# Seven block products instead of eight in a dense layer: Strassen's method over 256 tokens, and two SBUF buffers merged

## Chip, cores, metric

The kernel runs on one core of a Trainium2 chip. The time is the device time of one launch, in microseconds. Lower is better.

## What is computed

Three stages follow one another. A recurrent attention writes a row of 384 values for each of 3072 tokens. A routed layer sends each row to one of 8 experts (384 to 1024 to 384) and scales it by its gate. A dense layer (384 to 2048 to 384, with an ELU between) takes the rows of the second stage. The change is in the dense layer and in how its weights get ready.

```python
x = np.ascontiguousarray(attn_out.transpose(0, 2, 1, 3)).reshape(B * S, H * D)
x = _moe_ref(x=x, **moe_kwargs)       # for each expert: gate * (relu(x @ w1[e]) @ w2[e])

def _moe2_ref(x, w_in, w_out):        # x 3072 x 384, w_in 384 x 2048, w_out 2048 x 384
    h = x @ w_in
    g = np.where(h > 0.0, h, alpha * (np.exp(np.minimum(h, 0.0)) - 1.0))   # alpha = 1.0
    return (g @ w_out).astype(np.float32)
```

## The kernel before

Every large product is done in two f16 halves. A matrix is split into a high part and a low part, and three matmuls (high by high, high by low, low by high) are added up in PSUM. 

**Attention and routing.** `attention` runs first (lines below 850). `route` then turns the rows, takes the logits, and computes each token's place in the order sorted by expert. The first weights are staged meanwhile.

**Weights.** The class `Weights` brings each expert's weights and an eighth of the dense weights from HBM in nine pieces (j = 0 to 8) through three staging slots. Pieces 0 to 2 are w1, 3 to 6 are w2, 7 is two tiles of `w_in` and 8 is two tiles of `w_out`. SyncE issues the loads (L914), each of which waits until the piece three before it is split. ScalarE writes the high part (L920) and VectorE the low part (L935); `pieces_with` says after which tile of the hidden layer they do it. In the group of expert e they split the pieces of expert e+1: piece m with tile m, and piece 8 with piece 7 at the end.

**Experts.** In `experts`, `group` handles the first 352 rows of an expert, and a loop around `tail` handles the rest in steps of 64. For each of 8 hidden tiles TensorE does 9 matmuls of 352 columns (L1403), and two tiles later 9 more (L1414). ScalarE reads the hidden tile twice (L1486, L1487) and VectorE subtracts (L1543). At the group's end ScalarE and VectorE first split pieces 7 and 8, and then take the three output banks (L1499, L1556). The tail's matmuls have 64 columns (L1442, L1452), and its output matmuls wait for `t_lo` (L1563).

**Dense.** `dense` goes over 6 blocks of 512 tokens (two of them and the last written out, three in a loop). A block has 16 hidden tiles f. `hidden` does 9 matmuls of 512 columns (L1621), `output` then 12 matmuls of 384 columns (L1638) that add tile f to four banks, one for each 128 tokens. `hidden` runs two tiles ahead. Between them ScalarE copies h out of PSUM (L1677), VectorE takes min(h, 0) (L1706), ScalarE the exponential (L1679), VectorE forms g (L1709), ScalarE its high part (L1687) and VectorE the low part (L1716). The four output banks are taken by ScalarE (three, L1693) and VectorE (one, L1721) once a block; TensorE's first output matmul of the next block waits for both. GpSimd sends each 128 rows to their places by an indirect DMA (L1736).

**Buffers.** `rows_or_y` holds first the sorted rows of the attention (f32), later the experts' outputs `y_t` (two f16 halves). `xs_t` holds the sorted, turned rows that the experts read.

## Time and profile before

| | |
|---|---|
| median of 3 runs | 969.1 us (968.0 to 969.57) |
| the profiled execution's own time | 969.15 us |
| its span, first to last instruction | 967.2 us |
| granted TensorE clock, mean | 0.981 of 2.4 GHz |
| TensorE matmul busy | 882.9 us, 91% |
| TensorE weight loads busy | 601.4 us, 62% |
| VectorE busy | 570.6 us, 59% |
| ScalarE busy | 563.5 us, 58% |
| GpSimd busy | 265.7 us, 27% |

Attention takes the first 298 us, routing runs to about 342 us, the experts to 581.65 us, and the dense layer from there to the end. The profile calls TensorE's matmuls PE, its weight loads PEld, VectorE DVE, ScalarE ACT, GpSimd POOL, and SyncE's queue SPq. The busy time of a matmul row counts its whole latency, and matmuls overlap; what one costs in a stream is the distance between two starts.

### The profile page before, as it was taken

The page shows a single profiled execution, that of the slowest core. Times are in us where ns is not written, and L with a number is a line of the kernel's source. Part 1 is how long each engine was busy: PE and PEld are TensorE (multiplying, and loading weights), DVE is VectorE, ACT ScalarE, POOL GpSimd, SP SyncE. Part 2 cuts the span into 40 slices and gives each one's busy share as a digit, 9 for nine tenths or more (in the row PEclk, how much of TensorE's full clock was granted, in tenths as well). Part 3 has the DMA queues.
Part 4 walks back from the last instruction along what each step waited for, and adds up shares of the span by engine and source line. Part 5 has one row for each costly group of instructions (what it writes and reads, how often), then busy time and mean ns, then how long its engine had stood idle before and what let it go on. Part 6 is the DMA issues. An engine that isn't in the chain of part 4 may idle for free.

```text
span 967.2 us, 27558 instructions
## 1 busy us (share of the span) xinstructions
PE 882.9 (91%) x11625; PEld 601.4 (62%) x11625; DVE 570.6 (59%) x985; ACT 563.5 (58%) x1072; POOL 265.7 (27%) x329
## 2 busy tenths in 40 slices
PE   2899989998887479999999999999999999999995
PEld 2688878887875256666777774555555555555553
DVE  7778777777766777665566324444444444444442
ACT  3677777777875547666666434454454454544542
POOL 6577766766643374000000000001010010100101
PEclk9999999999998779999999999999999999999998
DMA  8145544444213366544455000000000000000000
GB/s 322 26 136 154 142 129 128 136 129 125 73 25 103 100 207 197 161 137 150 144 152 157 22 2 1 1 4 30 1 34 1 1 33 0 33 0 0 34 1 33
DMA packets 38687, 78.81 MB, mean 81 GB/s; under 512 B 4392, under 2 KB 27056, under 8 KB 38576
## 3 DMA queue, kind: packets, MB, share of 16 engines
q1 hardware_dynamic: 35504, 67.76, 23.2%
q0 software_dynamic: 3072, 9.44, 2.9%
q8 instruction: 86, 1.41, 0.6%
q14 instruction: 25, 0.20, 0.1%
HBM read 67.74 MB, written 9.44 MB: 80 GB/s over the span
## 4 chain that ended last, share of the span: by engine, by line
PE 57%; POOL 3%; ACT 3%; DVE 3%; issue 2%; DMA 0%; DVEq 0%; ACTq 0%; POOLq 0%
PE bank L1638 18%; PE bank L1621 18%; PE bank L1403 8%; PE bank L1414 8%; POOL rows_or_y L943 3%; PE bank L1452 2%; PE bank L1442 1%; ACT o_rows L1693 1%; DVE in_lane L1260 1%; PE bank L1088 1%; DMA rows_or_y<-x_rows,perm 0%; PE bank L1102 0%; DVE t_lo L1563 0%; POOL out L1736 0%; ACT t_hi L1505 0%
## 5 line engine op out<-in xcount | busy, mean ns | idle before, releaser
L1621 PE MATMUL bank<-rows_or_y,wd 128*128 128x512 f16 (+1 forms) x864 | 201.7, 379 | 1.3 <-DVE rows_or_y L1566 1.3
L1638 PE MATMUL bank<-wd,gd_hi 128*128 128x384 f16 x768 | 187.4, 326 | 1.3 <-DVE gd_lo L1716 0.7
L1736 POOL DMA_INDIRECT out<-o_rows,dest x24 | 25.5, 1062 | 550.9 <-POOLq L1745 497.4
L1621 PEld LDWEIGHTS bank<-rows_or_y,wd 128*128 128x128 f16 x864 | 84.4, 98 | 93.3 <-DVE rows_or_y L1566 1.4
L1638 PE MATMUL bank<-wd,gd_lo 128*128 128x384 f16 x384 | 125.2, 326 | 0.0
L1638 PEld LDWEIGHTS bank<-wd,gd_hi 128*128 128x128 f16 x768 | 74.6, 98 | 62.7 <-DVE gd_lo L1716 3.5
L694 DVE CAST_PREDICATED merge<-pair_mask,bankA 128x512 f16<-128x512 uint16 x120 | 85.1, 709 | 38.1 <-PE bankA L397 37.5
L1709 DVE SCALAR_TENSOR_TENSOR gd<-hd_exp,hd 128x512 f32<-128x512 f32 x96 | 66.5, 693 | 66.8 <-ACT hd_exp L1679 66.8
L1716 DVE SCALAR_TENSOR_TENSOR gd_lo<-gd,gd_hi 128x512 f16<-128x512 f32 x96 | 66.5, 692 | 64.4 <-ACT gd_hi L1687 64.4
L1687 ACT ACTIVATE gd_hi<-gd 128x512 f16<-128x512 f32 x96 | 60.5, 630 | 69.1 <-DVE gd L1709 69.0
L1677 ACT ACTIVATE hd<-bank 128x512 f32<-128x512 f32 x96 | 57.2, 596 | 70.6 <-PE bank L1621 70.5
L1403 PE MATMUL bank<-xs_t,we 128*128 x576 | 95.7, 315 | 1.5 <-DVE xs_t L1521 1.4
L1414 PE MATMUL bank<-h_hi,we 128*128 128x352 f16 x384 | 93.9, 313 | 0.0
L1679 ACT ACTIVATE hd_exp<-hd_neg 128x512 f32<-128x512 f32 x96 | 60.4, 629 | 47.9 <-DVE hd_neg L1706 47.9
L574 ACT CAST y_inv<-bankA 128x512 f16<-128x512 f32 x120 | 70.8, 590 | 22.2 <-PE bankA L419 20.4
L1706 DVE TENSOR_SCALAR hd_neg<-hd 128x512 f32<-128x512 f32 x96 | 41.0, 427 | 65.7 <-ACT hd L1677 65.6
L570 ACT CAST x_inv<-bankA 128x512 f16<-128x512 f32 x96 | 56.3, 587 | 39.6 <-PE bankA L408 39.3
L1403 PEld LDWEIGHTS bank<-xs_t,we 128*128 128x128 f16 x576 | 56.4, 98 | 30.8 <-issue 2.1
L935 DVE SCALAR_TENSOR_TENSOR we<-stage,we 128x768 f16<-128x768 f32 (+1 forms) x51 | 54.9, 1077 | 9.1 <-ACT we L920 9.1
L1414 PE MATMUL bank<-h_lo,we 128*128 128x352 f16 x192 | 60.0, 312 | 0.0
L1543 DVE TENSOR_TENSOR h_lo<-h,h_hi 128x352 f16<-128x352 f32 x64 | 33.5, 523 | 44.1 <-ACT h L1487 44.1
L397 PE MATMUL bankA<-x_inv,bt_hi 128*128 128x64 f16 x960 | 49.4, 194 | 9.1 <-DVE merge L694 2.9
(221 smaller groups left out, 1614.0 us busy)
## 6 DMA issues: line engine op xcount, KB each, us to landing
kq_t<-in_kq_rows SPq DMA_DIRECT2D x24, 512.0 KB, 4.1
stage<-in_moe_w SPq DMA_DIRECT2D x24, 512.0 KB, 3.8
stage<-in_moe_w SPq DMA_DIRECT2D x32, 384.0 KB, 3.6
k_tok<-in_k_pad SPq DMA_DIRECT2D x24, 384.0 KB, 4.4
k_norm<-in_k_tok SPq DMA_DIRECT2D x24, 192.0 KB, 4.6
v_in<-in_v_tok SPq DMA_DIRECT2D x24, 192.0 KB, 4.3
x_rows<-rows_or_y SPq DMA_DIRECT2D x48, 96.0 KB, 3.8
stage<-in_moe_w_in SPq DMA_DIRECT2D x8, 384.0 KB, 3.6
```

What stands on the lines that cost most here:

```text
L570: nc.scalar.copy(half_cols(x_inv[:, it.b], i, False), as_blocks(x_bank[:, :], i)).then_inc(s_x[i], 1)
L574: nc.scalar.copy(half_cols(y_inv[:, it.b], i, True), as_blocks(y_bank[:, :], i)).then_inc(s_yv[i], 1)
L694: nc.vector.copy_predicated(half_cols(merge[:, i], i, False), pair_mask[:, i, :].rearrange("p (n b) -> p n b", b=2 << i).unsqueeze(1) .to_ ...
L1403: last = nc.tensor.matmul(h_bank[m % 2][:, 0:GROUP], we1[:, par, a, c, P * m:P * m + P], xs[b][:, c, :], start=c == a == b == 0, stop=c == ...
L1414: last = nc.tensor.matmul(y_bank[c][:, 0:GROUP], we2[:, par, a, m, P * c:P * c + P], (h_lo if b else h_hi)[:, m % 4, :], start=m == a == b ...
L1621: last = nc.tensor.matmul(h_bank[f % 4][:, :], wd1[:, a, c, P * f:P * f + P], y_t[:, b, c, bass.ds(blk * NB, NB)], start=c == a == b == 0, ...
L1638: last = nc.tensor.matmul(o_bank[s][:, 0:DM], (g_lo if a else g_hi)[:, f % 4, P * s:P * s + P], wd2[:, b, f, :], start=f == a == b == 0, s ...
L1677: nc.scalar.activation(h[:, f % 4], h_bank[f % 4][:, :], ACT.Copy, scale=1 / SC / SC).then_inc(s_h, 1)
L1679: nc.scalar.activation(h_exp[:, f % 4], h_neg[:, f % 4], ACT.Exp).then_inc(s_exp, 1)
L1687: nc.scalar.activation(g_hi[:, f % 4], g_32[:, f % 4], ACT.Copy, scale=SC).then_inc(s_gh, 1)
L1709: nc.vector.scalar_tensor_tensor(out=g_32[:, f % 4], in0=h_exp[:, f % 4], scalar=-1.0, in1=h[:, f % 4], op0=ALU.add, op1=ALU.max).then_inc ...
L1716: nc.vector.scalar_tensor_tensor(out=g_lo[:, f % 4], in0=g_32[:, f % 4], scalar=SC, in1=g_hi[:, f % 4], op0=ALU.mult, op1=ALU.subtract).th ...
```

## The change

**Dense.** A block is now 256 tokens, and there are 12 of them. The hidden tiles are taken in pairs, 8 pairs a block. `hidden` does 18 matmuls of 256 columns into one bank. The second layer sees a pair as a 2 by 2 block matrix: two halves of 128 tokens by two hidden tiles, times two hidden tiles by two halves of 192 output columns. Strassen's method (in Winograd's form) needs seven products for it in place of eight. Each is three matmuls of 192 columns, so a pair takes 21. Four sums of g are formed by VectorE for each pair, and four sums of `w_out` once. Each product adds up over the 8 pairs in a half bank of its own, and at the end of a block the four quarters of the output come out of them: ScalarE takes the first (`take_first`), and VectorE does seven steps (`combine`). ScalarE now takes min(h, 0) as a Relu with a negative scale, so it has five operations a pair, and VectorE has seven. `hidden` runs four pairs ahead, in the last block up to six.

**Weight sums.** GpSimd makes four sums of each staged `w_out` piece (`add`), ScalarE and VectorE split them (`sums_high`, `sums_low`). Pieces 7 and 8 of expert e are now split at the end of expert e's own group (before: in the group ahead of it), with the sums behind them.

**Buffers.** `wd2` has grown by 7/4 and shares its memory with the sorted rows of the attention (`rows_or_wd`). The experts' outputs now share one buffer, `x_or_y`, with the sorted rows that the experts read, which lie 416 columns further on; the routing uses its start for its own turned rows. Some semaphores are merged.

The core of the diff follows. From `hidden` of the dense layer on, the removed lines are left out.

```diff
@@ class Weights @@
+    def turn(self, e, j):
+        if j < 7:
+            return j if e == 0 else NPC * e + j - 2
+        return NPC * e + j + 7 if e < E_N - 1 else NPC * e + j
...
-                [self.wd2[:, a, 2 * e:2 * e + 2, :] for a in range(2)])
+        return (slot[:, 0:3 * HD].rearrange("p (k d) -> p k d", k=3),
+                [self.wd2[:, e, a, 0:3, :] for a in range(2)])
...
+        if j == 8:
+            eng.wait_ge(self.s_sl, e + 1)
...
+    def add(self, pool, e):
+        self.staged(pool, e, 8)
+        need(pool, self.s_sl, e)
+        b = self.slot(e, 8)[:, 0:4 * HD].rearrange("p (k d) -> p k d", k=4)
+        t = self.sums
+        for k, x, y in ((0, b[:, 3], b[:, 2]), (2, b[:, 1], b[:, 3]), (1, b[:, 1], t[:, 0]), (3, b[:, 0], t[:, 1])):
+            if k in (1, 3):
+                pool.wait_ge(self.s_sum, 4 * e + k)
+            self.nc.gpsimd.tensor_tensor(t[:, k], x, y, ALU.subtract).then_inc(self.s_sum, 1)
+    def sums_high(self, act, e):
+        act.wait_ge(self.s_sum, 4 * e + 4)
+        self.nc.scalar.activation(self.wd2[:, e, 0, 3:7, :], self.sums[:], ACT.Copy, scale=SC).then_inc(self.s_sh, 1)
+    def sums_low(self, dve, e):
+        dve.wait_ge(self.s_sh, e + 1)
+        self.nc.vector.scalar_tensor_tensor(out=self.wd2[:, e, 1, 3:7, :], in0=self.sums[:], scalar=SC,
+                                            in1=self.wd2[:, e, 0, 3:7, :], op0=ALU.mult,
+                                            op1=ALU.subtract).then_inc(self.s_sl, 1)
@@ route @@
-        for j in range(NPC):
-            weights.load(sp, 0, j)
+        for j in range(7):
+            weights.load(sp, 0, j, (0, j - NSLOT) if j >= NSLOT else None)
...
-        weights.high(act, 0, 7)
-        weights.high(act, 0, 8)
@@ experts @@
     def pieces_with(e, m):
-        return [] if e == E_N else [m] if m < FC - 1 else [m, NPC - 1]
+        if m < FC - 1:
+            return [(e + 1, m)] if e + 1 < E_N else []
+        return [(e, 7), (e, 8)]
-        for q in range(NPC, E_N * NPC):
-            weights.load(sp, q // NPC, q % NPC)
+        order = [(0, j) for j in range(7)] + [pair for e in range(E_N) for m in range(FC) for pair in pieces_with(e, m)]
+        for q in range(7, len(order)):
+            weights.load(sp, *order[q], order[q - NSLOT])
     def gpsimd(pool):
         for t in range(AHEAD, NT):
             gather(nc, pool, pers, x_rows, t)
         nc.gpsimd.memset(x_t[:, :, :, NTOK:COLS], 0.0).then_inc(s_pad, 1)
+        for e in range(E_N):
+            weights.add(pool, e)
...
-                for j in pieces_with(e + 1, m):
-                    weights.high(act, e + 1, j)
+                for pair in pieces_with(e, m):
+                    weights.high(act, *pair)
+            weights.sums_high(act, e)
...
-        weights.low(dve, 0, 7)
-        weights.low(dve, 0, 8)
...
-                for j in pieces_with(e + 1, m):
-                    weights.low(dve, e + 1, j)
+                for pair in pieces_with(e, m):
+                    weights.low(dve, *pair)
+            weights.sums_low(dve, e)
@@ dense @@
-    NB = 4 * P
+    NB = 2 * P
-    LAG = 2
+    PAIRS = FC2 // 2
+    LAG = 4
+    FINAL_LAG = 6
+    RING = PAIRS
...
+    g_sum = sb("gd_sums", [P, 2, 5, P])
+    g_hi = sb("gd_hi", [P, RING, 7, P], F16)
+    g_lo = sb("gd_lo", [P, RING, 7, P], F16)
+    A12, A22, A11, S3, S1, S2, S4 = range(7)
+    B21, B22, B11, T1, T2, T3, T4 = range(7)
+    PRODUCTS = [(A11, B11, 0, 0), (A12, B21, 0, 1), (A22, T4, 1, 0),
+                (S3, T3, 2, 1), (S1, T1, 1, 1), (S2, T2, 2, 0), (S4, B22, 3, 0)]
+    FREE_AFTER = {0: 2, 1: 6, 2: 3, 3: 7}
+    STARTS = {0: 0, 1: 2, 2: 3, 3: 6}
+    STOPS = {0: 1, 1: 4, 2: 5, 3: 6}
...
     def tensor(pe):
+        def hidden(blk, p):
+            k = blk * PAIRS + p
+            need(pe, s_h, 2 * k - 6)
+            for j in range(2):
+                f = 2 * p + j
+                for c in range(DC):
+                    for a, b in ((0, 0), (0, 1), (1, 0)):
+                        last = nc.tensor.matmul(h_bank[p % 4][:, NB * j:NB * j + NB], wd1[:, a, c, P * f:P * f + P],
+                                                y_t[:, b, c, bass.ds(blk * NB, NB)], start=c == a == b == 0,
+                                                stop=c == DC - 1 and a == 1)
+            last.then_inc(s_hp, 1)
+        def output(blk, p):
+            k = blk * PAIRS + p
+            for i, (left, right, to, half) in enumerate(PRODUCTS):
+                if i in (0, 3):
+                    pe.wait_ge(s_gl, 2 * k + (1 if i == 0 else 2))
+                if p == 0 and i == STARTS[to] and follows(blk):
+                    if to == 0:
+                        pe.wait_ge(s_of, blk)
+                    pe.wait_ge(s_oc, 7 * blk - 7 + FREE_AFTER[to])
                 for a, b in ((0, 0), (0, 1), (1, 0)):
+                    last = nc.tensor.matmul(o_bank[to][:, HD * half:HD * half + HD], (g_lo if a else g_hi)[:, p, left, :],
+                                            wd2[:, p, b, right, :], start=p == a == b == 0 and i == STARTS[to],
+                                            stop=p == PAIRS - 1 and a == 1 and i == STOPS[to], skip_group_check=True)
+            if p == PAIRS - 1:
                 last.then_inc(s_op, 1)
         pe.wait_ge(pers["s_tyl"], pe.snap(pers["done"][pe], min_val=1, max_val=E_N * TAILS) + 1)
+        weights.ready(pe, E_N - 1, 8)
+        for p in range(LAG):
+            hidden(0, p)
         def body(blk):
+            for p in range(PAIRS):
+                hidden(blk + (p + LAG) // PAIRS, (p + LAG) % PAIRS)
+                output(blk, p)
         def last_block(blk):
+            ahead = LAG
+            for p in range(PAIRS):
+                while ahead < min(PAIRS, FINAL_LAG + p + 1, LAG + 2 * p + 2):
+                    hidden(blk, ahead)
+                    ahead += 1
+                output(blk, p)
     def scalar(act):
+        def expand(blk, p):
+            k = blk * PAIRS + p
+            act.wait_ge(s_hp, k + 1)
+            nc.scalar.activation(h_neg[:, p % 2], h_bank[p % 4][:, :], ACT.Relu, scale=-1 / SC / SC).then_inc(s_h, 1)
+            need(act, s_g, 5 * k - 9)
+            nc.scalar.activation(h[:, p % 2], h_bank[p % 4][:, :], ACT.Copy, scale=1 / SC / SC).then_inc(s_h, 1)
+            act.wait_ge(s_h, 2 * k + 1)
+            nc.scalar.activation(h_exp[:, p % 2], h_neg[:, p % 2], ACT.Exp, scale=-1.0).then_inc(s_exp, 1)
+        def highs(blk, p):
+            k = blk * PAIRS + p
+            act.wait_ge(s_g, 5 * k + 1)
+            nc.scalar.activation(g_hi[:, p, 0:3], g_32[:, p % 2, 0:3], ACT.Copy, scale=SC).then_inc(s_gh, 1)
+            act.wait_ge(s_g, 5 * k + 5)
+            nc.scalar.activation(g_hi[:, p, 3:7], g_sum[:, p % 2, 1:5], ACT.Copy, scale=SC).then_inc(s_gh, 1)
+        def take_first(done):
+            act.wait_ge(s_op, done)
+            need(act, s_oc, 7 * done - 7)
+            nc.scalar.activation(first[:], o_bank[0][:, 0:HD], ACT.Copy, scale=1 / SC / SC).then_inc(s_of, 1)
         def body(blk):
+            for p in range(PAIRS):
+                expand(blk, p)
+                if p == LAG - 1 and follows(blk):
+                    take_first(blk)
+                if p or follows(blk):
+                    highs(blk if p else blk - 1, (p - 1) % PAIRS)
...
+        highs(BLOCKS - 1, PAIRS - 1)
+        take_first(BLOCKS)
     def vector(dve):
+        def values(blk, p):
+            k = blk * PAIRS + p
+            g, t = g_32[:, p % 2], g_sum[:, p % 2]
+            dve.wait_ge(s_exp, k + 1)
+            need(dve, s_gl, 2 * k - 2)
+            nc.vector.scalar_tensor_tensor(out=g.rearrange("p q n -> p (q n)"), in0=h_exp[:, p % 2], scalar=-1.0,
+                                           in1=h[:, p % 2], op0=ALU.add, op1=ALU.max).then_inc(s_g, 1)
+            dve.wait_ge(s_g, 5 * k + 1)
+            nc.vector.tensor_tensor(t[:, 0:2], g[:, 0:4:2], g[:, 1:4:2], ALU.subtract).then_inc(s_g, 1)
+            nc.vector.tensor_tensor(t[:, 2], g[:, 3], g[:, 1], ALU.add).then_inc(s_g, 1)
+            dve.wait_ge(s_g, 5 * k + 2)
+            nc.vector.tensor_tensor(t[:, 3], g[:, 1], t[:, 1], ALU.subtract).then_inc(s_g, 1)
+            nc.vector.tensor_tensor(t[:, 4], t[:, 0], t[:, 1], ALU.add).then_inc(s_g, 1)
+        def lows(blk, p):
+            k = blk * PAIRS + p
+            for i, (lo, src) in enumerate(((slice(0, 3), g_32[:, p % 2, 0:3]), (slice(3, 7), g_sum[:, p % 2, 1:5]))):
+                dve.wait_ge(s_gh, 2 * k + i + 1)
+                nc.vector.scalar_tensor_tensor(out=g_lo[:, p, lo], in0=src, scalar=SC, in1=g_hi[:, p, lo],
+                                               op0=ALU.mult, op1=ALU.subtract).then_inc(s_gl, 1)
+        def combine(done):
+            def step(n, to, bank, half, plus, after):
+                dve.wait_ge(s_oc, 7 * done - 7 + after) if after else None
+                nc.vector.scalar_tensor_tensor(out=to, in0=o_bank[bank][:, HD * half:HD * half + HD], scalar=1 / SC / SC,
+                                               in1=plus, op0=ALU.mult, op1=ALU.add).then_inc(s_oc, 1)
+            dve.wait_ge(s_of, done)
+            need(dve, s_out, (done - 1) * 32)
+            u = [upper[:, i] for i in range(3)]
+            step(1, u[0], 2, 0, first[:], 0)
+            step(2, o_rows[:, 0, 0:HD], 0, 1, first[:], 0)
+            step(3, u[1], 2, 1, u[0], 1)
+            step(4, u[2], 1, 1, u[0], 0)
+            step(5, o_rows[:, 1, HD:DM], 1, 1, u[1], 3)
+            step(6, o_rows[:, 1, 0:HD], 1, 0, u[1], 0)
+            step(7, o_rows[:, 0, HD:DM], 3, 0, u[2], 4)
         def body(blk):
+            for p in range(PAIRS):
+                if p == LAG - 1 and follows(blk):
+                    combine(blk)
+                values(blk, p)
+                if p or follows(blk):
+                    lows(blk if p else blk - 1, (p - 1) % PAIRS)
...
+        lows(BLOCKS - 1, PAIRS - 1)
+        combine(BLOCKS)
     def gpsimd(pool):
+        def send_block(done):
+            need(pool, s_out, (done - 1) * 32)
+            nc.gpsimd.tensor_copy(dest[:], perm[:, bass.ds(done * 2 - 2, 2)]).then_inc(s_place, 1)
+            pool.wait_ge(s_place, 2 * done - 1)
+            pool.wait_ge(s_oc, 7 * done)
+            pool.sem_inc(s_place, 1)
+            for s in range(2):
...
     def body(blk):
+            send_block(blk + 1)
...
+        send_block(BLOCKS)
+        pool.wait_ge(s_out, 32 * BLOCKS)
@@ build @@
-        rows_or_y = sb("rows_or_y", [P, DC * COLS])
+        rows_or_wd = sb("rows_or_wd", [P, E_N * 7 * HD])
         pers = {
+            "wd2": rows_or_wd[:, :].bitcast(F16).rearrange("p (e a k d) -> p e a k d", e=E_N, a=2, k=7),
+            "xrows": rows_or_wd[:, 7 * HD:7 * HD + NT * DM].rearrange("p (t w) -> p t w", t=NT),
...
-        pers["wd2"] = sb("wd2", [P, 2, FC2, DM], F16)
+        xy = sb("x_or_y", [P, 2, DC, SHIFT + COLS], F16)
+        pers["xy"], pers["y_t"], pers["x_t"] = xy, xy[:, :, :, 0:COLS], xy[:, :, :, SHIFT:SHIFT + COLS]
```

The instruction rows of both kernels show the order on each engine; `x` counts repeats of a row. TensorE, at the start of the second block of the dense layer, before (the last rows of `hidden`, then the first output tile):

```order
L1621 MATMUL bank<-rows_or_y,wd 128x512 [waits dense_h_ready]
L1621 MATMUL bank<-rows_or_y,wd 128x512 x8
L1638 MATMUL bank<-wd,gd_hi 128x384 [waits dense_g_low_ready,dense_out_rows_by_vector,dense_out_rows_by_scalar]
L1638 MATMUL bank<-wd,gd_hi 128x384
L1638 MATMUL bank<-wd,gd_lo 128x384
```

and now, inside the loop over blocks (`gd_hi` and `gd_lo` are the halves of g and of its sums, `rows_or_wd` holds `wd2`):

```order
L1683 MATMUL bank<-x_or_y,wd 128x256 x11
L1692 ISA
L1696 ISA [waits dense_first_product_read,dense_low_ready]
L1698 MATMUL bank<-rows_or_wd,gd_hi 128x192 [waits dense_out_steps]
L1698 MATMUL bank<-rows_or_wd,gd_hi 128x192
L1698 MATMUL bank<-rows_or_wd,gd_lo 128x192
L1698 MATMUL bank<-rows_or_wd,gd_hi 128x192 x2
L1698 MATMUL bank<-rows_or_wd,gd_lo 128x192
L1696 REGISTER_ALU
L1698 MATMUL bank<-rows_or_wd,gd_hi 128x192 [waits dense_out_steps]
```

One wait on stored rows has become four on steps of `combine`, the first ahead of product 1, the next ahead of product 3. VectorE, one hidden tile of the dense layer before:

```order
L1706 TENSOR_SCALAR hd_neg<-hd 128x512 [waits dense_h_ready]
L1709 SCALAR_TENSOR_TENSOR gd<-hd_exp,hd 128x512 [waits dense_exp_ready]
L1716 SCALAR_TENSOR_TENSOR gd_lo<-gd,gd_hi 128x512 [waits dense_g_high_ready]
```

and one pair now, which stands for the same number of elements:

```order
L1764 SCALAR_TENSOR_TENSOR gd<-hd_exp,hd 128x512 [waits dense_low_ready,dense_exp_ready]
L1767 TENSOR_TENSOR gd_sums<-gd 128x256 [waits dense_g_and_sums_steps]
L1768 TENSOR_TENSOR gd_sums<-gd 128x128
L1770 TENSOR_TENSOR gd_sums<-gd,gd_sums 128x128 [waits dense_g_and_sums_steps]
L1771 TENSOR_TENSOR gd_sums<-gd_sums 128x128
L1777 SCALAR_TENSOR_TENSOR gd_lo<-gd,gd_hi 128x384 [waits dense_high_ready]
L1777 SCALAR_TENSOR_TENSOR gd_lo<-gd_sums,gd_hi 128x512 [waits dense_high_ready]
```

Three operations have become seven. ScalarE at the end of an expert's group, before (pieces 7 and 8 of the dense weights, then the output banks and the tail):

```order
L920 ACTIVATE wd<-stage 128x3x256 [waits weights_staged1]
L920 ACTIVATE wd<-stage 128x768 [waits weights_staged2]
L1499 ISA [waits expert_out_in_psum]
L1499 ACTIVATE rows_or_y<-bank 128x352
```

and now:

```order
L942 ACTIVATE wd<-stage 128x3x256 [waits weights_staged2]
L942 ACTIVATE rows_or_wd<-stage 128x576 [waits weights_staged0]
L974 ACTIVATE rows_or_wd<-weight_sums 128x768 [waits weight_sums_steps]
L1544 ISA [waits expert_out_in_psum]
L1544 ACTIVATE x_or_y<-bank 128x352
```

One operation that waits for GpSimd has moved in ahead of the output banks; VectorE has its counterpart (L979) at the same place.

## Rows read from the trace of the kernel before

**Rows 1.** Stretch view, 700 to 940 us: window, length, busy times, clock, DMA.
```profile
700.00:940.00 240.00, 239.50 (x1290) 125.71 (x1289) 113.10 (x188) 118.69 (x197) 18.41 (x20) 1.00 0.04 14
```

**Rows 2.** Costliest groups of the page: count, busy us, mean ns, idle before.
```profile
L1621 PE MATMUL bank<-rows_or_y,wd 128*128 128x512 f16 (+1 forms) x864 | 201.7, 379 | 1.3 <-DVE rows_or_y L1566 1.3
L1638 PE MATMUL bank<-wd,gd_hi 128*128 128x384 f16 x768 | 187.4, 326 | 1.3 <-DVE gd_lo L1716 0.7
```

**Rows 3.** Timeline of TensorE, dense layer: start us, length us, line, count.
```profile
702.77 2.11 PE L1621 MATMUL bank<-rows_or_y,wd 128*128 128x512 f16 x9
704.71 0.49 PE L1638 MATMUL bank<-wd,gd_hi 128*128 128x384 f16 x2
...
706.66 2.10 PE L1621 MATMUL bank<-rows_or_y,wd 128*128 128x512 f16 x9
...
765.37 2.11 PE L1621 MATMUL bank<-rows_or_y,wd 128*128 x9
```

**Rows 4.** Timeline of TensorE in an expert's tail, outputs from first to last of 72.
```profile
541.55 0.19 PE L1452 MATMUL bank<-t_hi,we 128*128 128x64 f16 x1 [0.21 <-DVE t_lo L1563]
...
543.62 0.19 PE L1452 MATMUL bank<-t_hi,we 128*128 128x64 f16 x1
```

**Rows 5.** Groups of instructions: the weight loads of those matmuls.
```profile
L1452 PEld LDWEIGHTS bank<-t_hi,we 128*128 128x128 f16 x480 | 21.7, 98 | 3.3 <-issue 3.3
```

**Rows 6.** Groups of instructions: VectorE and ScalarE operations by size.
```profile
L1709 DVE SCALAR_TENSOR_TENSOR gd<-hd_exp,hd 128x512 f32<-128x512 f32 x96 | 66.5, 693 | 66.8 <-ACT hd_exp L1679 66.8
L1679 ACT ACTIVATE hd_exp<-hd_neg 128x512 f32<-128x512 f32 x96 | 60.4, 629 | 47.9 <-DVE hd_neg L1706 47.9
L1566 DVE SCALAR_TENSOR_TENSOR rows_or_y<-bank,rows_or_y 128x192 f32 x10 | 3.6, 360 | 22.3 <-ACT rows_or_y L1508 22.3
L1508 ACT ACTIVATE rows_or_y<-bank 128x192 f32 x10 | 3.3, 334 | 20.1 <-PE bank L1452 20.1
```

**Rows 7.** Timeline of VectorE in the routing: two operations that depend on each other.
```profile
321.29 0.29 DVE L1235 TENSOR_TENSOR shifted<-lg,mx 128x128 f32<-128x128 f32 x1
321.62 0.29 DVE L1236 SCALAR_TENSOR_TENSOR cand<-shifted,eidx 128x128 f32<-128x128 f32 x1
```

**Rows 8.** Timelines of SyncE's queue, VectorE and ScalarE, end of expert 1's group.
```profile
401.31 0.37 SPq L914 DMA_DIRECT2D stage<-in_moe_w_out  x1
403.02 0.96 DVE L935 SCALAR_TENSOR_TENSOR we<-stage,we 128x768 f16<-128x768 f32 x1 [0.20 <-ACT we L920]
...
404.83 1.58 ACT L920 ACTIVATE wd<-stage 128x768 f16<-128x768 f32 x2
405.71 1.83 DVE L935 SCALAR_TENSOR_TENSOR wd<-stage,wd 128x768 f16<-128x768 f32 x2 [0.20 <-ACT wd L920]
407.35 1.37 ACT L1499 ACTIVATE rows_or_y<-bank 128x352 f32 x3 [0.94 <-PE bank L1414]
409.94 0.43 DVE L1563 TENSOR_TENSOR t_lo<-t,t_hi 128x256 f16<-128x256 f32 x1 [0.51 <-ACT t L1506]
```

**Rows 9.** Loads of piece 8, 395 to 470 us: KB each, median us to landing.
```profile
stage<-in_moe_w_out SPq DMA_DIRECT2D x3, 384.0 KB, 3.2
```

**Rows 10.** Timeline of VectorE, end of expert 0's group.
```profile
382.46 1.38 DVE L1556 SCALAR_TENSOR_TENSOR rows_or_y<-bank,rows_or_y 128x352 f32 x3
```

**Rows 11.** Groups of instructions: GpSimd's two-input operations by size.
```profile
L283 POOL TENSOR_TENSOR k_sq<-k_norm 128x384 f32<-128x384 f32 x20 | 17.0, 848 | 5.6 <-DMA k_norm<-in_k_tok 4.5 <-DVE norm L653 1.1
L929 POOL TENSOR_TENSOR we<-stage,we 128x768 f16<-128x768 f32 x4 | 7.5, 1885 | 6.6 <-ACT stage L922 6.6
L293 POOL TENSOR_TENSOR norm<-norm,beta_t 128x32 f32<-128x32 f32 x5 | 1.3, 254 | 0.2
```

**Rows 12.** Program's end, chain and timeline: first send, last matmul, last send.
```profile
955.73 0.74 issue
956.47 0.98 POOL out L1736
...
957.69 0.33 PE L1638 MATMUL bank<-wd,gd_lo 128*128 128x384 f16 x1
...
960.28 0.96 POOL L1736 DMA_INDIRECT out<-o_rows,dest  x1 [0.30 <-issue]
```

226 lines of the change are left out of this document (65 added, 161 removed).

## The prediction, made before the change was run

> **What bounds the kernel now.** I read the stretch view first, for which engine is full in the dense layer and at what clock. From 700 to 940 us TensorE is busy for 239.50 of 240.00 us, VectorE for 113.10 and ScalarE for 118.69, and the granted clock is 1.00 of 2.4 GHz [rows 1]. The costliest groups show no idle time worth the name ahead of the two matmul lines [rows 2]. So the dense layer is a stream of matmuls, and it lasts as long as the matmuls are apart.
>
> The timeline gives that distance. Nine matmuls of 512 columns take 704.71 − 702.77 = 1.94 us, 0.2156 each; the twelve of 384 columns behind them take 706.66 − 704.71 = 1.95 us, 0.1625 each [rows 3]. At 2.4 GHz 512 and 384 columns are 0.2133 and 0.1600 us, so a matmul costs its columns and about 0.0025 us. That holds far below: 72 matmuls of 64 columns start from 541.55 to 543.62, 0.0292 each, against 0.0267 for the columns [rows 4]. A block of 16 tiles should take 16 × 3.89 = 62.29 us; it takes 765.37 − 702.77 = 62.60 [rows 3]. The 0.31 us is where TensorE waits for the output banks of the block before.
>
> **The matmuls.** The hidden part goes from 864 matmuls of 512 columns [rows 2] to 12 × 8 × 18 = 1728 of 256, at 0.1067 + 0.0025 = 0.1092 us. 188.7 against 186.3 us: +2.4. The output part goes from 1152 of 384 columns (768 with a high part of g as weights [rows 2], and half as many with a low part) to 12 × 8 × 21 = 2016 of 192, at 0.0825 us. 166.3 against 187.2 us: −20.9. Together −18.5 us, if the spacing law holds at 192 and 256. Both lie between 64 and 384 columns, which were both measured, so I give this 0.5 us either way.
>
> **Whether weights can be loaded that fast.** A weight load is shown with 98 ns [rows 5], more than the 82.5 ns that I allow a matmul of 192 columns. But those very loads belong to the matmuls that follow each other every 29 ns [rows 4], so 98 ns is a latency that overlaps. The Trainium skill speaks against this change here: TensorE: Matmul & The Clock Gate, section "LDWEIGHTS (loading the stationary operand)", gives 128 columns 107 ns, and "Back-to-back issue gap" says that spacing is set by both instructions. By that rule (an estimate) the output part would take 2016 × 0.107 = 215.7 us, not 166.3; the 29 ns above do not agree.
>
> **VectorE and ScalarE in a pair.** A pair has as many elements as a tile had, but more operations. VectorE: g 0.69 (512 elements), one sum of 256 and three of 128 elements, low parts of 384 and 512. 128 elements take 0.29 and 512 take 0.69 [rows 6, 7], so 256 about 0.43 and 384 about 0.56. 0.69 + 0.43 + 3 × 0.29 + 0.56 + 0.69 = 3.24 us. Operations in a row overlap: two of 768 elements take 1.83, one alone 0.96, so 0.09 is saved at each [rows 8]; only where one needs the other's result is there a gap of 0.04 (321.29 + 0.29 to 321.62 [rows 7]). With five overlaps and two gaps a pair takes 2.9 us. ScalarE: five operations of at most 512 elements, 0.63 each [rows 6]: 3.15 us, less with overlap. A pair of matmuls lasts 18 × 0.1092 + 21 × 0.0825 = 3.70 us. Both fit, VectorE with 0.8 us to spare; TensorE's four pairs of lead cover the chain of six operations. The Relu in place of VectorE's minimum is in that sum, and costs nothing more.
>
> **The end of a block.** Behind the last matmul (its latency is 0.33, so its result comes some 0.3 us after the stream has gone on) ScalarE needs 0.33 for 192 elements [rows 6], and VectorE takes seven steps of 0.36, the next starting some 0.28 later. Step 6, for which product 3 waits, ends after 0.3 + 0.33 + 5 × 0.28 + 0.36 = 2.4 us, plus hand-overs, with the register work that now stands ahead of these waits, 0.3. TensorE gets there after one hidden pair and two products, 1.96 + 6 × 0.0825 = 2.46 us. So it stalls 0.3 us, at 11 boundaries: +3.3 us. From below nothing (all steps overlap, no hand-over), from above 0.9 each (no overlap: 5 × 0.12 more), 9.9. I take 0.3, since the overlap has a row. What goes: five stalls of 0.31 and the wait of 0.7 at the last tile [rows 2, 3]: −2.3 us. In the last block six pairs of lead take its place: after the last hidden pair VectorE still has less than three pairs, 8.7 us, and TensorE seven outputs of 1.73, 12.1 us.
>
> VectorE is also held up by `combine` for about 2.3 us a block, 0.3 a pair. 2.9 + 0.3 = 3.2 is still under 3.70.
>
> **The end of the program.** Before, from the last matmul's start to the span's end: 967.2 − 957.69 = 9.5 us, with the last of four sends at 960.28, 2.6 us behind that start, and 6.9 us from there to the end [rows 12]. Now both sends wait for all of `combine`: 0.3 + 0.33 + 6 × 0.28 + 0.36, with hand-overs 3.0 us; then 0.74 until GpSimd is off, as ahead of the first send before, one more send 0.96 + 0.30, and the same 6.9 [rows 12]: 11.9 us. +2.4 us; 2.0 to 3.2. Sends of earlier blocks, two instead of four, lie under TensorE as before.
>
> **The experts' end of group.** The load of piece 8 is issued at 401.31 [rows 8] and lands 3.2 us later [rows 9], at 404.5. GpSimd then does four sums of 192 elements. 32 elements take 0.254 and 384 take 0.848, so 192 about 0.52: 2.1 us. But 768 elements of split took 1.885 where that line gives 1.50, a fourth more [rows 11]; so up to 2.6 us, to 407.2. ScalarE's new split of 768 (0.84; two take 1.58) ends at 408.0, where the output banks were begun at 407.35; VectorE's new split (0.96) and three bank reads (1.4, less one overlap) then end at 410.3, and `t_lo` starts there instead of at 409.94 [rows 8]. The tail's output waits for `t_lo` [rows 4], so all of that is on the path: 0.3 us. Without the fourth it is nothing; with a landing 0.5 later, 0.8. I take 0.3, for experts 1 to 6. The Trainium skill, SBUF — State Buffer, section "Who interferes with whom", has GpSimd's reads contend with a VectorE instruction that has two SBUF inputs, as the splits of pieces 7 and 8 have; the 1.885 agrees in kind.
>
> Expert 0: VectorE has no idle time ahead of its bank reads at 382.46 [rows 10], so most of 0.87 us (one more split of 768, overlapped) shows: 0.7. Expert 7: nothing, its pieces are there early and no others are due. Sum 6 × 0.3 + 0.7: +2.5 us; 0.7 to 5.5.
>
> One staging slot now comes free only after the sums, some 1.5 us later than before, but the piece that takes it is due three tiles into the next group: nothing. Two splits gone from the routing's end and the first group: VectorE had them while TensorE did the first hidden tiles, nothing. Merged semaphores and the shared buffers: the same order of events, nothing.
>
> **Sum.** −18.5 + 3.3 − 2.3 + 2.4 + 2.5 = −12.6 us. The profiled execution's own time was 969.15 us, 0.05 above the median of 969.1: 956.6 us. About 0.2% is what a measurement can tell from no change.
>
> **The rivals.**
> Forecast: TensorE still bounds the dense layer, the waits cost some of the gain. With the ends above: all low 950.5, all high 967.5; I call 950.5 to 963 this case, chance 0.77.
>
> Waits near their upper ends: 0.9 us at each block boundary (9.9) and 0.8 at each expert (5.5), with TensorE still the bound. −18.5 + 9.9 − 2.3 + 3.2 + 5.5 = −2.2, and 0.5 more for the spacing: 963 to 967.5. For it: the steps of `combine` are chained on one engine behind another. Against it: the overlap of [rows 8]. Chance 0.11.
>
> VectorE becomes the bound, and it is slower. If nothing overlaps on it, because its seven short operations each wait on a semaphore, a pair takes 3.24 + 7 × 0.04 = 3.52, and a block's end 7 × 0.40 + 0.6 = 3.4, 0.43 a pair: 3.95. It decides from 3.70 on. 96 × 3.95 = 379.2 instead of 355.0, less the 3.3 of stalls it swallows: 977.5 us. For it: three operations have become seven. Against: the measured overlap, also at waits already met. Chance 0.07.
>
> The weight load binds: loads follow each other no faster than their 98 ns [rows 5] when each matmul has other weights in a larger stream. 2016 output matmuls then take 197.6 us instead of 166.3: 987.9 us. Against it: the 29 ns of [rows 4]. Chance 0.05. The two sections of the Trainium skill named above are for it.
>
> **How the numbers follow.** 956.6 is the forecast case. 951 to 965 holds nearly all of the first case and half of the second, about 0.8. Faster: the first case and most of the second, 0.86. Slower: the last two, 0.12. Within 0.2%: 0.02.
>
> **What would show it.** 1. The hidden matmuls start 109 ns apart and the output ones 82 to 83; 98 or more at the latter would mean the weight load. 2. Pairs follow each other every 3.70 us, and VectorE is busy for under 90% of the dense layer. 3. The stall at a block's start sits ahead of product 3 and is about 0.3 us. 4. In an expert, `t_lo` starts 0 to 0.8 us later after the group's end, behind `weight_sums`. 5. From the last matmul to the span's end 11.5 to 12.5 us. A clock under 1.00 in the dense layer, or idle time of TensorE for `gd_lo`, would make the forecast wrong.

## The result and the profile after

The changed kernel takes 963.5 us (median), the kernel before 969.4 us: the ratio is 0.994, with a 95% interval of 0.9929 to 0.9952. It is faster, but by 5.9 us where I had forecast 12.5 (12.6 against the profiled execution). 963.5 lies near the upper end of my range, 951 to 965.

Of the two profiled executions the span goes from 967.2 to 960.6 us, −6.6. I cut both into three at TensorE's first hidden matmul of the experts and at the dense layer's first matmul. The stretch view of the change, with the length in the second column:

```profile
347.10:593.86 246.76, 229.73 (x2656) 0.99 0.42 124
593.86:960.60 366.74, 355.37 (x3744) 0.99 0.04 13
```

and of the kernel before:

```profile
347.40:581.65 234.25, 228.26 (x2656) 0.99 0.44 132
581.65:967.20 385.55, 375.06 (x2016) 0.99 0.04 13
```

What is ahead of the experts is 0.3 us shorter, the experts are **12.5 us longer**, and the dense layer with the end is **18.8 us shorter**. My sum had +2.5 for the experts and −18.5 + 3.3 − 2.3 + 2.4 = −15.1 for the rest. So the dense layer gave more than I had forecast, and the experts took most of it back.

**The dense layer.** The stretch that answers to [rows 1], 100 us longer: busy times of TensorE, its weight loads, VectorE, ScalarE and GpSimd, then the clock.

```profile
600.00:940.00 340.00, 340.00 (x3581) 320.34 (x3579) 281.29 (x732) 242.54 (x482) 30.49 (x33) 1.00 0.04 13
```

TensorE has no idle time in it, at the full clock; VectorE is at 83% (it was at 47%). The groups that answer to [rows 2] have no idle time ahead of the output part:

```profile
L1683 PE MATMUL bank<-x_or_y,wd 128*128 (+1 forms) x1728 | 203.4, 273 | 1.3 <-DVE x_or_y L1610 1.3
L1698 PE MATMUL bank<-rows_or_wd,gd_hi 128*128 128x192 f16 x1344 | 173.9, 246 | 0.0
L1698 PE MATMUL bank<-rows_or_wd,gd_lo 128*128 128x192 f16 x672 | 165.3, 246 | 0.0
```

The timeline of one pair answers to [rows 3]:

```profile
642.39 2.13 PE L1683 MATMUL bank<-x_or_y,wd 128*128 128x256 f16 x18
644.36 0.33 PE L1698 MATMUL bank<-rows_or_wd,gd_hi 128*128 128x192 f16 x2
...
646.09 0.49 PE L1683 MATMUL bank<-x_or_y,wd 128*128 128x256 f16 x3
```

18 matmuls of 256 columns take 644.36 − 642.39 = 1.97 us, 109 ns each, and 21 of 192 take 646.09 − 644.36 = 1.73 us, 82.4 ns each. A pair lasts 3.70 us. These are the forecast's numbers.

**The end of a block.** TensorE, VectorE and ScalarE around the end of the second block; 660.80 is the block's last matmul, 663.36 the first one of product 3.

```profile
660.80 0.25 PE L1698 MATMUL bank<-rows_or_wd,gd_lo 128*128 128x192 f16 x1
660.88 2.13 PE L1683 MATMUL bank<-x_or_y,wd 128*128 x18
661.16 0.33 ACT L1744 ACTIVATE od_first<-bank 128x192 f32<-128x192 f32 x1 [0.21 <-PE bank L1698]
661.62 0.36 DVE L1783 SCALAR_TENSOR_TENSOR od_upper<-bank,od_first 128x192 f32<-128x192 f32 x1 [1.41 <-ACT od_first L1744]
...
662.69 0.88 DVE L1783 SCALAR_TENSOR_TENSOR o_rows<-bank,od_upper 128x192 f32<-128x192 f32 x3
663.26 0.25 PE L1698 MATMUL bank<-rows_or_wd,gd_lo 128*128 128x192 f16 x1
663.36 0.34 PE L1698 MATMUL bank<-rows_or_wd,gd_hi 128*128 128x192 f16 x2
```

Steps 5 to 7 start at 662.69 and end at 663.57, 0.26 apart, so step 6 ends at about 663.3. Product 3 would follow at 663.26 + 0.08 = 663.34; it starts at 663.36. The stall is 0.02 us, where I had 0.3.

**The end of an expert's group.** Expert 1, which answers to [rows 8]:

```profile
402.04 0.37 SPq L932 DMA_DIRECT2D stage<-in_moe_w_out  x1
405.30 1.42 POOL L969 TENSOR_TENSOR weight_sums<-stage 128x192 f32<-128x192 f32 x2 [25.42 <-DMA stage<-in_moe_w_out]
406.42 1.12 DVE L957 SCALAR_TENSOR_TENSOR wd<-stage,wd 128x768 f16<-128x768 f32 x1
406.68 2.36 POOL L969 TENSOR_TENSOR weight_sums<-stage,weight_sums 128x192 f32<-128x192 f32 x2
407.46 1.14 DVE L957 SCALAR_TENSOR_TENSOR rows_or_wd<-stage,rows_or_wd 128x576 f16<-128x576 f32 x1
409.08 0.84 ACT L974 ACTIVATE rows_or_wd<-weight_sums 128x768 f16<-128x768 f32 x1 [2.12 <-POOL weight_sums L969]
409.83 1.16 ACT L1544 ACTIVATE x_or_y<-bank 128x352 f32 x3
...
412.12 0.75 DVE L1607 TENSOR_TENSOR t_lo<-t,t_hi 128x256 f16<-128x256 f32 x2
412.69 0.19 PE L1496 MATMUL bank<-t_hi,we 128*128 128x64 f16 x1 [1.68 <-DVE t_lo L1607]
```

GpSimd is at the four sums from 405.30 to 409.04, 3.74 us; in the other six of experts 0 to 6 the timeline has 3.25 to 3.76. ScalarE stands idle for 2.12 us until they are there; the three output banks, which it could have read before, wait behind it, the tail's `t_hi` and `t_lo` behind those, and TensorE for 1.68 us behind `t_lo`. TensorE's waits by what ended them (total us, times, longest):

```profile
PE bank L1496 <- DVE t_lo L1607: 13.1, 10, 2.7
```

The same wait was 2.3 us in 10 before. That is +10.8 of the 12.5 us.

**The clock.** The rest is in expert 3, whose wait is the longest. The timeline, and the stretch view behind it (window, length, TensorE busy, clock, DMA share, GB/s):

```profile
468.31 0.19 PE L1496 MATMUL bank<-t_hi,we 128*128 128x64 f16 x1 [2.74 <-DVE t_lo L1607]
```

```profile
469.00:469.50 0.50, 0.50 (x24) 1.00 0.79 320
469.50:470.00 0.50, 0.50 (x19) 0.68 0.09 33
470.00:472.00 2.00, 2.00 (x27) 0.50 0.03 8
472.00:473.00 1.00, 1.00 (x5) 0.50 0.00 0
473.00:473.50 0.50, 0.50 (x4) 0.90 0.00 0
473.50:475.00 1.50, 1.50 (x12) 1.00 0.00 0
```

TensorE sat idle for 2.74 us and went on at 468.31, and some 1.4 us later the granted clock fell from 2.4 to 1.2 GHz until about 473.1. The wait is the longest because the load of piece 8 came late there: it was issued at 456.57, and the first sum starts at 461.07, 4.5 us behind it, where expert 1 has 3.26. The loss is each window's length times what its clock lacks to 1.00: 0.5 × 0.32 + 3.0 × 0.50 + 0.5 × 0.10 = 1.7 us. 10.8 + 1.7 = 12.5.

**The end of the program.** The last matmul is issued at 948.98, the two sends start at 952.38 and 953.65, the span ends at 960.6: 11.6 us, where I had 11.9 and the kernel before 9.5 [rows 12].

### The profile page after: what moved, and what is told of

Read it like the earlier page. It is cut to its first block and busy times, and to the rows that moved or that the text cites. A ratio compares the mean times of both kernels' runs of the same rounds, so it can differ in the third digit from the quotient of the medians.

```text
span 960.6 us, 32829 instructions
## 1 busy us (share of the span) xinstructions
PE 862.7 (90%) x13353; PEld 738.9 (77%) x13353; DVE 693.1 (72%) x1454; ACT 629.1 (65%) x1267; POOL 298.2 (31%) x367
## 5 line engine op out<-in xcount | busy, mean ns | idle before, releaser
L1683 PE MATMUL bank<-x_or_y,wd 128*128 (+1 forms) x1728 | 203.4, 273 | 1.3 <-DVE x_or_y L1610 1.3
L1683 PEld LDWEIGHTS bank<-x_or_y,wd 128*128 128x128 f16 x1728 | 167.6, 98 | 19.0 <-DVE x_or_y L1610 1.4
L1698 PE MATMUL bank<-rows_or_wd,gd_hi 128*128 128x192 f16 x1344 | 173.9, 246 | 0.0
L1698 PE MATMUL bank<-rows_or_wd,gd_lo 128*128 128x192 f16 x672 | 165.3, 246 | 0.0
L1698 PEld LDWEIGHTS bank<-rows_or_wd,gd_hi 128*128 128x128 f16 x1344 | 122.0, 98 | 2.8
L1728 ACT ACTIVATE hd_neg<-bank 128x512 f32<-128x512 f32 x96 | 57.3, 597 | 95.6 <-PE bank L1683 95.5
L1447 PE MATMUL bank<-x_or_y,we 128*128 x576 | 96.7, 318 | 1.5 <-DVE x_or_y L1566 1.5
L1698 PEld LDWEIGHTS bank<-rows_or_wd,gd_lo 128*128 128x128 f16 x672 | 65.8, 98 | 0.0
L1777 DVE SCALAR_TENSOR_TENSOR gd_lo<-gd_sums,gd_hi 128x512 f16<-128x512 f32 x96 | 65.7, 685 | 0.0
L1739 ACT ACTIVATE gd_hi<-gd_sums 128x512 f16<-128x512 f32 x96 | 60.3, 628 | 3.9 <-DVE gd_sums L1771 3.8
```

The costliest lines, as they stand in the source:

```text
L1447: last = nc.tensor.matmul(h_bank[m % 2][:, 0:GROUP], we1[:, par, a, c, P * m:P * m + P], xs[b][:, c, :], start=c == a == b == 0, stop=c == ...
L1683: last = nc.tensor.matmul(h_bank[p % 4][:, NB * j:NB * j + NB], wd1[:, a, c, P * f:P * f + P], y_t[:, b, c, bass.ds(blk * NB, NB)], start= ...
L1698: last = nc.tensor.matmul(o_bank[to][:, HD * half:HD * half + HD], (g_lo if a else g_hi)[:, p, left, :], wd2[:, p, b, right, :], start=p = ...
L1728: nc.scalar.activation(h_neg[:, p % 2], h_bank[p % 4][:, :], ACT.Relu, scale=-1 / SC / SC).then_inc(s_h, 1)
L1739: nc.scalar.activation(g_hi[:, p, 3:7], g_sum[:, p % 2, 1:5], ACT.Copy, scale=SC).then_inc(s_gh, 1)
L1777: nc.vector.scalar_tensor_tensor(out=g_lo[:, p, lo], in0=src, scalar=SC, in1=g_hi[:, p, lo], op0=ALU.mult, op1=ALU.subtract).then_inc(s_gl, 1)
```

## The experiments

My theory after the result: ScalarE waits for GpSimd's four sums ahead of the output banks, and the sums are slow because they run beside VectorE's splits. That costs the experts 12.5 us. The rivals: the added splits on ScalarE and VectorE are what makes `t_lo` late, or the lower clock is a cause of its own.

**The splits of the sums, one feature tile later** (and the same two edits in `vector`, with `sums_low`).

```diff
                 for pair in pieces_with(e, m):
                     weights.high(act, *pair)
-            weights.sums_high(act, e)
+                if m == 0 and e > 0:
+                    weights.sums_high(act, e - 1)
+            if e == E_N - 1:
+                weights.sums_high(act, e)
```

> The same work, but ScalarE's and VectorE's splits of an expert's four sums stand behind the first feature tile of the next expert's group (expert 7's stay at its own group's end), so that no output bank waits for GpSimd. Theory (GpSimd's sums, 3.7 us instead of my 2.1 to 2.6, and ScalarE's wait for them, are what makes t_lo late): TensorE's waits for t_lo fall from 13.1 us in 10 to 2 to 4 us, the stretch from 381 us to the dense layer's first matmul shrinks from 212.9 to 202 to 204 us, and the time is 952.5 to 955, about 0.985 of the kernel before. Rival A (the new splits themselves crowd ScalarE and VectorE at the end of a group, GpSimd only stands beside them): the splits of pieces 7 and 8 are still there, so half of the 10.8 us stays, 957 to 959 us. Rival B (the lost time is the lower clock in 470 to 500 us and not these waits): 962 to 964 us.

948.5 us, 0.979 of the kernel before (0.976 to 0.981). The profile:

```profile
PE bank L1496 <- DVE t_lo L1613: 2.4, 10, 0.3
```

```profile
342.10:576.58 234.48, 228.85 (x2655) 0.99 0.42 131
576.58:943.30 366.72, 355.37 (x3744) 0.99 0.04 13
```

The waits are back at 2.4 us, the experts at 234.5 us (234.25 before the change), and the dense layer is as the change has it. The clock did not fall in the experts once they were running at 2.4 GHz, so it had followed the waits and is no cause of its own. The other rival is not settled by this run, since the splits of the sums have left the end of the group together with the wait; the next one keeps them there. The trace gives 12.3 us over the change; the median is 15 us below the change's, against an expected 8.5 to 11. This profiled execution reached the experts at 342.1 us, 5 us earlier than the change's, in stages that the edit does not touch; the kernel below that has the same edit and another end reached them at 347.6. So I count 12.3 us for the edit and leave the rest as spread. My expectation was low by the clock, 1.7 us, which I had left out of it.

**No sums by GpSimd.**

```diff
-        for e in range(E_N):
-            weights.add(pool, e)
+        nc.gpsimd.memset(weights.sums[:], 0.0).then_inc(weights.s_sum, 1)
...
-        act.wait_ge(self.s_sum, 4 * e + 4)
+        act.wait_ge(self.s_sum, 1)
```

> Leaves out GpSimd's four sums of each expert: the tile they fill is set to zero once, and is split into high and low parts at the same places as before (four of the seven right-hand operands of the products are then zero). Theory (the wait for GpSimd is the cause): ScalarE goes from its split of piece 8 straight to the split of the sums at about 407 instead of 409.1 in expert 1, t_lo starts at about 409.9 to 410.3 instead of 412.1, TensorE's waits for t_lo fall from 13.1 us to 2.5 to 4.5 us, time 953 to 956. Rival A (the splits themselves): ScalarE's and VectorE's work is all still there, so the waits stay at 9 us or more and the time at 960 to 963.

948.0 us, 0.979 (0.977 to 0.982). The time is lower than the 953 to 956 that I expected; the experts take 233.57 us, 13.2 less than in the change, where I had counted 8.6 to 10.6 of waits and no clock. 10.0 us of it are the waits for `t_lo` and 1.7 the clock, which did not fall; 1.0 are shorter waits for `x_or_y` ahead of first matmuls (3.8 to 2.8 us), and the last 0.5 I leave open. TensorE waits for `t_lo` 3.1 us in 10, and the one long wait among them is expert 0's, so the other nine have 0.2 us each, as before the change. Expert 0's:

```profile
381.90 0.19 PE L1495 MATMUL bank<-t_hi,we 128*128 128x64 f16 x1 [1.06 <-DVE t_lo L1606]
```

So in experts 1 to 6 the added splits cost nothing on the path, and all of the loss goes with GpSimd's sums. In expert 0 it is the other way round: its 0.7 us comes from the split. The groups also show what GpSimd did to VectorE's splits. First the change, then this kernel (count, then min/median/max in ns):

```profile
L957 DVE SCALAR_TENSOR_TENSOR rows_or_wd<-stage,rows_or_wd x8: 747/1141/1147, 381.6 to 581.2; 128x576 f16<-128x576 f32 x8
```

```profile
L957 DVE SCALAR_TENSOR_TENSOR rows_or_wd<-stage,rows_or_wd x8: 744/751/754, 378.5 to 566.3; 128x576 f16<-128x576 f32 x8
```

**The sums without VectorE's splits beside them.**

```diff
         src, dst = self.split(e, j)
+        if j >= 7:
+            if (e, j) == (0, 7):
+                for i in range(E_N):
+                    self.nc.vector.memset(self.wd1[:, 1, :, i * FD + 1:i * FD + FD], 0.0)
+                    self.nc.vector.memset(self.wd2[:, i, 1, 0:3, 1:HD], 0.0)
+            src, dst = src[:, :, 0:1], [d[:, :, 0:1] for d in dst]
```

> Leaves out most of VectorE's low parts of pieces 7 and 8 (one column of each chunk is still written, the rest is zero, set once in expert 0's group), so that VectorE reads almost nothing while GpSimd makes the sums; GpSimd's four sums and ScalarE's splits are untouched. Theory (the sums are slow because they run beside VectorE's splits of pieces 7 and 8, which read two operands in SBUF): the four sums of expert 1 take 0.58 to 0.60 us each, 2.4 to 2.6 us together instead of 3.74, and TensorE's waits for t_lo fall by some 7 to 9 us. Rival (GpSimd is slowed by its own hand-overs, or by ScalarE's split): the sums still take 3.4 us or more together.

The timeline of the sums of expert 1:

```profile
412.17 1.49 POOL L975 TENSOR_TENSOR weight_sums<-stage 128x192 f32<-128x192 f32 x2 [35.56 <-DMA stage<-in_moe_w_out]
413.62 1.25 POOL L975 TENSOR_TENSOR weight_sums<-stage,weight_sums 128x192 f32<-128x192 f32 x2
```

2.70 us from 412.17 to 414.87, where the change needed 3.74. The chained pair takes 588 ns in the median and 872 at most; in the change it was 986 and 1302:

```profile
L975 POOL TENSOR_TENSOR weight_sums<-stage,weight_sums x16: 583/588/872, 375.3 to 552.4; 128x192 f32<-128x192 f32 x16
```

```profile
L969 POOL TENSOR_TENSOR weight_sums<-stage,weight_sums x16: 587/986/1302, 377.7 to 554.1; 128x192 f32<-128x192 f32 x16
```

TensorE's waits for `t_lo` are 16.5 us in 10, but 10.8 of that is expert 0's wait, which my clearing of the low parts on VectorE causes. The other nine come to 5.7 us, against 13.1 − 1.0 = 12.1 in the change: 6.4 less, where I expected 7 to 9. In experts 1 to 6 alone the waits are 5.0 us, against 11.4 in the change and 1.4 before it. So the theory holds in kind, but the contention is not all of the loss: with sums of 2.7 us, 3.6 us of waits stay, 0.6 in each expert. VectorE's own splits of pieces 7 and 8 are all but gone here too, so the 6.4 us hold what these cost as well. I had put the sums a little too low (2.4 to 2.6, measured 2.7, since VectorE's `h_lo` still runs beside the first). The time, 960.8 us in one run, holds my own stall of 10.8 us and the lower clock behind it (0.82 of 2.4 GHz from 381 to 410 us), so it tells nothing by itself.

**The last block in another order, with the edit of the first experiment.**

```diff
+                step(1, u[0], 2, 0, first[:], 0)
+                step(2, o_rows[:, 0, 0:HD], 0, 1, first[:], 0)
+                step(3, u[2], 1, 1, u[0], 1)
+                step(4, u[1], 2, 1, u[0], 0)
+                step(5, o_rows[:, 0, HD:DM], 3, 0, u[2], 3)
+                step(6, o_rows[:, 1, HD:DM], 1, 1, u[1], 4)
+                step(7, o_rows[:, 1, 0:HD], 1, 0, u[1], 0)
...
-            pool.wait_ge(s_oc, 7 * done)
+            pool.wait_ge(s_oc, 7 * done - (2 if final else 0))
```

> The edit of e1_sums_later, and in the last block the seven steps in another order: the four that fill the first half of the rows stand first, and the first of the two sends waits for five steps instead of seven (the second for all seven). Theory: against e1_sums_later the first send starts two steps of 0.27 us earlier, and the second, which has to wait for the first to be issued (1.27 us between the two starts), as much: 0.5 us less from the last matmul to the span's end, 11.0 instead of 11.5; 0.0005 in the ratio, hardly to be told in the time. Rival: the end is set by the second send's wait for step 7, then nothing changes.

950.1 us, 0.980 (0.977 to 0.982), not to be told apart from the first. The stretch from the dense layer's first matmul is 366.2 us, 0.5 less, and the timeline shows the first send 940.17 − 937.31 = 2.86 us behind the last matmul instead of 3.40 (935.11 − 931.71 in the first experiment, 952.38 − 948.98 in the change):

```profile
937.31 0.25 PE L1704 MATMUL bank<-rows_or_wd,gd_lo 128*128 128x192 f16 x1
...
940.17 0.96 POOL L1835 DMA_INDIRECT out<-o_rows,dest  x1 [16.29 <-DVE o_rows L1789]
```

The expected 0.5 us is there, too small for the time to show. Either of these two kernels is some 19 to 20 us faster than the kernel before.

**An eighth product.**

```diff
+            for a, b in ((0, 0), (0, 1), (1, 0)):
+                last = nc.tensor.matmul(o_bank[3][:, HD:DM], (g_lo if a else g_hi)[:, p, A22, :],
+                                        wd2[:, p, b, B11, :], start=p == a == b == 0,
+                                        stop=p == PAIRS - 1 and a == 1, skip_group_check=True)
```

> Adds an eighth product: three more matmuls of 192 columns in each of the 96 pairs, into a half of a bank that nobody reads (operands of other products are used again). Theory (the dense layer lasts as long as its matmuls are apart, 82.4 ns at 192 columns, and nothing else binds): 288 more matmuls cost 288 x 0.0824 = 23.7 us, a pair goes from 3.70 to 3.94 us, the stretch from the dense layer's first matmul to the span's end from 366.7 to 390.2 to 390.8 us. Rival (another engine is level with TensorE in a pair): less than 20 us more. With the eighth product the output part is as long as it would be without Strassen's method at this spacing.

From 597.0 us, the first dense matmul, to the span's end at 987.5 us it is 390.5 us: +23.8 over the change's 366.7, for 288 matmuls 82.6 ns each. TensorE alone bounds the dense layer, and 288 of 192 columns cost what the spacing says. Although nobody reads that half of the bank, the added product changes the output, and why it does is not shown; only this kernel's time is used. This and the three kernels below are read from one profiled run each.

**More work for VectorE.** The smaller kernel adds the second of these lines, into a tile of 256 elements, the larger one both.

```diff
+            nc.vector.tensor_tensor(spare[:, p % 2, 0:512], h_exp[:, p % 2], h[:, p % 2], ALU.add)
+            nc.vector.tensor_tensor(spare[:, p % 2, 512:768], h_exp[:, p % 2, 0:256], h[:, p % 2, 0:256], ALU.add)
```

> Adds one VectorE addition of 256 elements of two operands in SBUF to each pair, into a tile that nobody reads. VectorE is busy for 281.3 of 340 us, 3.06 us of each pair's 3.70. Theory (VectorE has 0.6 us a pair to spare, and the six-operation chain is covered by the four pairs of lead): 3.4 to 3.5 us a pair, and the dense layer does not get longer, 366.7 us within 0.5. Rival (VectorE is level with TensorE already, its idle time being hand-overs): 0.34 to 0.43 us in each of 96 pairs, +30 us or more.

> Adds two VectorE additions, of 512 and of 256 elements, to each pair, into a tile that nobody reads. Theory: with overlap they cost 0.60 + 0.34 us, VectorE needs 3.06 + 0.94 = 4.0 us a pair and becomes the bound, the dense layer is 96 x 0.3 = 29 us longer (25 to 35), and TensorE waits for gd_lo. Rival (the lead of four pairs or the overlap lets it pass): less than 15 us.

With 256 elements the dense layer takes 963.0 − 596.1 = 366.9 us, no longer, and VectorE is busy for 311.14 us of 340, 3.39 us a pair. With 768 it takes 996.4 − 592.2 = 404.2 us, +37.5, a little more than I expected (25 to 35). The stretch and TensorE's waits of the larger one:

```profile
600.00:940.00 340.00, 321.58 (x3254) 295.44 (x3253) 333.63 (x833) 220.20 (x434) 27.54 (x30) 0.97 0.03 12
```

```profile
PE bank L1699 <- DVE o_rows L1786: 18.0, 16, 5.1
PE bank L1699 <- DVE gd_lo L1780: 3.1, 2, 2.0
```

The waits are 21.1 us of the 37.5, and mostly not for `gd_lo`, as I had expected, but for `combine`: at a block's end VectorE is behind by the lead that it has used up. The clock stood at a mean of 0.97 here; in the wait of 5.1 us that ends at 637.84 it fell to 0.50, and came back at about 642. My 29 us had no clock in it. Taken window by window (half a microsecond, TensorE's busy time times what the clock lacks to 1.00), the clock accounts for some 11.7 of the other 16.4 us, an estimate from the stretch view; 4.7 us I did not trace.

**Product 3 waits for one step more.**

```diff
-    FREE_AFTER = {0: 2, 1: 6, 2: 3, 3: 7}
+    FREE_AFTER = {0: 2, 1: 7, 2: 3, 3: 7}
```

> In each block product 3, which overwrites the second output bank, waits for all seven steps of combine instead of six. In the profile of the change product 3 starts at once, 2.46 us after the block's last matmul has been issued, and step 6 has just ended (2.43). Theory (the chain of steps is there just in time, one step's pitch of 0.27 us is all that is missing): TensorE stalls 0.25 to 0.3 us ahead of product 3 at each of 11 boundaries, the dense layer to the span's end takes 366.7 + 2.6 to 3.3 us. Rival (there is slack that the trace does not show): no change, under 0.5 us.

From 594.9 to 964.1 us: 369.2, +2.5, just under the expected 2.6 to 3.3. At one boundary the timeline of TensorE shows the gap, 664.79 instead of 664.42 + 0.08:

```profile
664.42 0.25 PE L1698 MATMUL bank<-rows_or_wd,gd_lo 128*128 128x192 f16 x1
664.79 0.34 PE L1698 MATMUL bank<-rows_or_wd,gd_hi 128*128 128x192 f16 x2
```

That is 0.29 us, about one step's pitch. So the chain of `combine` is there just in time in the changed kernel: it has no slack to lose.

## Why the prediction was right in its direction and wrong in its size

**The experts' end of group failed.** I had 0.3 us for each of experts 1 to 6, from the rows of GpSimd by size: 2.1 us for four sums, 2.6 with a fourth added for contention. One sum alone takes 0.585 to 0.595 us instead of my 0.52, and beside VectorE's splits of pieces 7 and 8 it takes up to 1.30, more than twice. The four came to 3.74 us in expert 1. And the other side of the contention was missing from the sum: VectorE's 576-element split takes 1.14 instead of 0.75 us while GpSimd reads. The waits ahead of the tail's outputs rose by 10.1 us in experts 1 to 6 where I had 1.8. Without GpSimd's sums they are gone, and with the splits of the sums moved they are gone too. Contention was the larger part of the miss: with VectorE's splits cut to a sliver 6.4 of the 10.1 us went. The rest of the chain was too low as well, since the 3.6 us that stayed, with sums of 2.7 us, are twice my 1.8, which I had worked out with 2.6.

The mechanism, with its place, was in the text: the change puts `t_lo` behind `weight_sums`, with 0.8 us as the upper end of its price. What failed is the term for the contention, and the row that I took for it. The 1.885 us for 768 elements [rows 11] is a mean over four, three of 1.64 and one of 2.62. The timeline of the kernel before has them apart, with what VectorE did beside them:

```profile
315.84 1.64 POOL L929 TENSOR_TENSOR we<-stage,we 128x768 f16<-128x768 f32 x1 [1.33 <-ACT stage L922]
316.17 1.49 DVE L1200 SCALAR_TENSOR_TENSOR x_t<-bank,x_t 128x384 f16<-128x384 f32 x3 [1.20 <-ACT x_t L1156]
```

```profile
330.63 4.77 DVE L1260 TENSOR_TENSOR in_lane<-lanes,pos_lo 128x1024 f16<-128x1024 f16 x2
331.69 2.62 POOL L929 TENSOR_TENSOR we<-stage,we 128x768 f16<-128x768 f32 x1
```

```profile
324.37 1.64 POOL L929 TENSOR_TENSOR we<-stage,we 128x768 f16<-128x768 f32 x1 [3.41 <-ACT stage L922]
324.62 1.47 DVE L1235 TENSOR_TENSOR shifted<-lg,mx 128x64 f32<-128x64 f32 x1
```

Beside VectorE operations that read a bank and one operand in SBUF it takes 1.64 us, beside one that reads two operands in SBUF and was already running 2.62, 1.6 times as long. In the third view VectorE's operation also reads two operands in SBUF, but began after GpSimd's; GpSimd takes 1.64 and VectorE pays: 1.47 us for 64 elements, where 128 on the same line take 0.29 [rows 7]. The splits of pieces 7 and 8 read two operands in SBUF, so a price like these was to be expected, on one engine or the other. With 1.6 as the factor my own 0.52 gives 4 × 0.52 × 1.6 = 3.3 us, and the 0.59 measured later 3.8; experts 0 to 6 show 3.25 to 3.76. That much could have been read before the run.

The Trainium skill, SBUF — State Buffer, section "Who interferes with whom", says that a VectorE instruction with two SBUF inputs contends with a GpSimd instruction that reads SBUF, and that one with at most one SBUF input, outside the two-port modes, does not. The traces agree: no loss on either side beside the one kind, and beside the other 2.62 instead of 1.64 us on GpSimd's side or 1.47 us on VectorE's; in the changed kernel up to 1302 instead of 587 ns on GpSimd's and 1141 instead of 751 ns on VectorE's. I had named that rule and then priced it by a mean over both kinds.

**The clock was not in the sum.** I had made a clock under 1.00 a sign of error for the dense layer alone. It fell in the experts, behind the longest of the new waits, for 1.7 us. The length of the wait does not decide it alone: in the kernel with 256 more elements on VectorE, whose experts are the same, it fell behind waits of 1.87 and 2.06 us and stayed at 1.00 behind one of 2.42.

**Expert 0 was right:** 0.7 forecast, 1.00 − 0.31 = 0.69 measured, and by the right cause, since it stays without GpSimd's sums.

**The stall at a block's start was too high:** 0.3 us at 11 boundaries, +3.3, measured 0.02. The chain from the end of the stream to step 6 was 2.4 us as worked out (661.16 to 663.3, and 0.28 ahead of it), but the 0.3 that I added for hand-overs and register work was not there: only 0.13 us lies between ScalarE's read and step 1. With one step more the stall is 0.23 to 0.29, so the arithmetic of steps and pitch holds, and this one addend was wrong (the sum was 2.7 − 2.46 = 0.24, rounded up to 0.3). It gave 3.1 of the 3.7 us by which the dense layer did better.

**The matmul stream was right:** 109 and 82.4 ns, 355.1 us from the first dense matmul to the last (948.98 − 593.86), and 355.0 worked out. The spacing of columns plus 2.5 ns holds at 192 and 256 columns with new weights for each matmul, and no weight load of 98 ns stands in its way. The Trainium skill, TensorE: Matmul & The Clock Gate, section "LDWEIGHTS (loading the stationary operand)", gives a load of 128 columns 107 ns; taken as a bound on the spacing, as my estimate from it did, it does not agree with the 82.4 ns measured here.

**VectorE was right:** 83% busy, with room for 256 elements more in a pair and not for 768. The rival in which it becomes the bound needs 3.70 us a pair; it stood at 3.06.

**A slip in a small term:** 16 × 3.89 is 62.24 and not 62.29, so the old block boundary cost 0.36 us instead of 0.31, and what goes there comes to −2.5 instead of −2.3.

**The program's end was right within 0.3 us:** 11.6 us, forecast 11.9, +2.1 instead of +2.4.

So the errors were −3.7 us in the dense layer and +10.0 in the experts, −0.3 ahead of them, +6.0 together. That the time still fell inside my range is luck in part: the dense layer's error hid over a third of that of the experts. The case that I called waits near their upper ends, 963 to 967.5, gives the measured time but not its composition: it had 9.9 us at the block boundaries, where there was nothing, and 5.5 in the experts, where there were 12.5.

## What to carry to other kernels

A wait that is put ahead of other work on an engine that takes its work in the program's order is priced by all that stands behind it: ScalarE's 2.1 us of idle time held up three bank reads, the tail's high parts and in the end TensorE. Where nobody needs the result yet, as here the sums until the dense layer, put its consumer after the work that is due, at a place where the producer has long been done; that one move was worth 12.3 us, about twice what the whole change had brought.

Price an operation on GpSimd that reads SBUF by a row that had the same kind of VectorE operation beside it, not by a group's mean, and price the loss on both engines. And count an idle TensorE twice where the wait is long: the wait, and what the clock may take behind it.

## What the runs showed of the hardware

A GpSimd subtraction of 128 x 192 elements takes 0.585 to 0.595 us with nothing beside it and up to 1.30 beside VectorE's splits; a VectorE split of 576 elements goes from 0.75 to 1.14 us. With VectorE's splits cut to a sliver the four subtractions took 2.70 us instead of 3.74.

After an idle time of 2.74 us TensorE's clock fell to 1.2 GHz, some 1.4 us after the engine had gone on; after one of 2.31 us in the next expert it did not (1.00 from 495 to 505 us). But the length of the idle time is no measure by itself. In the kernel with 256 more elements on VectorE the granted clock fell to 0.50 at about 555.9 us, behind a wait of only 1.87:

```profile
554.99 0.19 PE L1496 MATMUL bank<-t_hi,we 128*128 128x64 f16 x1 [1.87 <-DVE t_lo L1607]
```

In the same kernel a wait of 2.42 us, which ends at 414.03, left it at 1.00 (380 to 420 us).
